# Four of five t steps of a triangular solve as block transposes on VectorE, in a delta-rule attention kernel

**Trace summary.** How to read it: one execution, slowest core, us unless ns; L and a number is a source line. 1 busy time by engine, 2 the same in 40 slices (tenths; PEclk the granted TensorE clock), 3 DMA queues, 4 the chain that set the end, 5 groups by cost and what they waited for, 6 DMA issues and landing times.

```text
span 889.1 us, 31663 instructions
## 1 busy us (share of the span) xinstructions
PE 827.0 (93%) x13800; PEld 771.4 (87%) x13800; DVE 578.7 (65%) x1116; ACT 438.0 (49%) x833; POOL 311.2 (35%) x366
## 2 busy tenths in 40 slices
PE   2788988998999898899999999999999999999998
PEld 1677877877878787679999999999999999999997
DVE  6897978898878788657616426346465835646534
ACT  5776767776767666447124124234344433334221
POOL 7785757786748472204100000000012121121220
PEclk9999999999989899899999999999999999999999
DMA  8122111111111200301000000001410100100101
GB/s 298 55 62 105 50 47 45 52 53 44 51 46 34 63 25 22 119 5 52 2 0 1 1 1 0 0 1 63 168 37 0 55 1 1 53 0 0 54 1 54
DMA packets 21681, 38.25 MB, mean 43 GB/s; under 512 B 1841, under 2 KB 15665, under 8 KB 21553
## 3 DMA queue, kind: packets, MB, share of 16 engines
q1 hardware_dynamic: 21552, 36.35, 12.5%
HBM read 31.56 MB, written 4.72 MB: 41 GB/s over the span
## 4 chain that ended last, share of the span: by engine, by line
PE 81%; DVE 6%; issue 6%; ACT 3%; POOL 2%; DMA 1%; SPq 0%; POOLq 0%; DVEq 0%; ACTq 0%
PE dense_ps L1105 16%; PE dense_ps L1107 16%; PE dense_ps L1106 16%; PE t_ps L876 4%; PE front_ps L840 4%; PE z_ps L885 4%; PE t_ps L863 3%; PE side_ps L943 2%; PE front_ps L827 2%; PE side_ps L985 2%; PE t_ps L872 1%; PE extra_ps L997 1%; PE side_ps L968 1%; PE t_ps L852 1%; DVE w_more L678 1%
## 5 line engine op out<-in xcount | busy, mean ns | idle before, releaser
L1307 POOL TENSOR_TENSOR vn_f<-vn_f 128x384 f32<-128x384 f32 x24 | 24.5, 1023 | 393.6 <-ACT vn_f L1352 393.6
L1105 PE MATMUL dense_ps<-w_spatial_pair,vn_pair 128*128 128x384 f32 x336 | 112.2, 334 | 0.0
L1106 PE MATMUL dense_ps<-w_spatial_pair,vn_pair 128*128 128x384 f32 x336 | 112.2, 334 | 0.0
L1107 PE MATMUL dense_ps<-w_spatial_pair,vn_pair 128*128 128x384 f32 x336 | 112.2, 334 | 0.0
L678 DVE TENSOR_TENSOR w_more<-t_ps,ident_band_lower 64x256 f16<-64x256 f32 x192 | 80.2, 418 | 20.9 <-PE t_ps L863 18.0
L465 ACT ACTIVATE t<-t_ps 128x512 f16<-128x512 f16 (+1 forms) x144 | 59.9, 417 | 35.4 <-PE t_ps L876 32.8
L1548 DVE TENSOR_TENSOR vn_pair<-vn_f,vn_pair 128x384 fp32r<-128x384 f32 x48 | 31.6, 661 | 58.7 <-ACT vn_pair L1314 58.7
L1105 PEld LDWEIGHTS dense_ps<-w_spatial_pair,vn_pair 128*128 128x128 f32 x336 | 63.1, 188 | 0.0
L1106 PEld LDWEIGHTS dense_ps<-w_spatial_pair,vn_pair 128*128 128x128 f32 x336 | 63.1, 188 | 0.0
L1107 PEld LDWEIGHTS dense_ps<-w_spatial_pair,vn_pair 128*128 128x128 f32 x336 | 63.1, 188 | 0.0
L1484 DVE BATCH_NORM_STATS2 stats<-v_u_f 128x6 f32<-128x512 f32 x24 | 16.6, 694 | 62.6 <-ACT v_u_f L1372 62.4
(11 more groups left out here) (228 smaller groups left out, 2648.4 us busy)
## 6 DMA issues: line engine op xcount, KB each, us to landing
qT_in<-in_q SPq DMA_DIRECT2D x24, 256.0 KB, 4.0
k_in<-in_k SPq DMA_DIRECT2D x24, 192.0 KB, 3.2
v_in<-in_v SPq DMA_DIRECT2D x24, 192.0 KB, 2.4
outT<-g_f SPq DMA_DIRECT2D x6, 576.0 KB, 3.2
w_spatial_f<-in_w_spT SPq DMA_DIRECT2D x3, 768.0 KB, 7.1
w_in_f<-in_k SPq DMA_DIRECT2D x3, 576.0 KB, 6.8
x_f<-in_k SPq DMA_DIRECT2D x3, 576.0 KB, 8.9
w_in_f<-in_w_in SPq DMA_DIRECT2D x1, 1536.0 KB, 8.0
```

What stands on the lines that cost most here:

```text
L1105: mm(out, lhs(LO), rhs(HI), start=first, stop=False)
L1106: mm(out, lhs(HI), rhs(LO), start=False, stop=False)
L1107: return mm(out, lhs(HI), rhs(HI), start=False, stop=last)
L1307: tt(ta[:, r], ta[:, r], xt[:, r], ALU.mult).then_inc(zr_full, 1)
```

**Old kernel.**

| | before |
|---|---|
| median of three runs | 886.49 us |
| span of the profiled execution | 889.1 us |
| PE busy | 827.0 us (93%), 13800 matmuls |
| VectorE (DVE) busy | 578.7 us (65%) |
| ScalarE (ACT) busy | 438.0 us (49%) |
| GpSimd (POOL) busy | 311.2 us (35%) |
| chain that ended last | PE 81%, DVE 6%, issue 6%, ACT 3%, POOL 2%, DMA 1% |

**Task.**

```python
def _attn_ref(q, k, v, beta):                     # q, k, v: (4, 8, 768, 48)
    k_n = k / (np.linalg.norm(k, axis=-1, keepdims=True) + 1e-06)
    state = np.zeros((B, H, D, D), dtype=np.float32)
    for t in range(S):
        kt, vt, bt = (k_n[:, :, t], v[:, :, t], beta[:, :, t, None])
        y[:, :, t] = np.einsum('bhd,bhde->bhe', q[:, :, t], state)
        v_old = np.einsum('bhde,bhd->bhe', state, kt)
        state = state + bt[:, :, :, None] * np.einsum('bhd,bhe->bhde', kt, vt - v_old)
    return y
# then, on x = y as (4, 768, 384):
#   h = relu(x @ w_in); u, v = halves of h; v_n = layer norm of v
#   x = (u * (w_spatial @ v_n + b_spatial)) @ w_out
#   theta = x @ w_theta; y = w_tok_r @ (x * cos theta) + w_tok_i @ (x * sin theta)
#   result = (x + y) + relu((x + y) @ w_ch)
```

**Change tried.** A block of z that is at most 32x32 can be turned over within 32x32 blocks, so for levels 0 to 3 t is written by one 32x32 block transpose of z on VectorE (128x512, f16, both in SBUF). The t steps of these levels on TensorE and their copies on ScalarE are gone; level 4 keeps both. The old half of z is added in PSUM by a matmul with the identity at every level (before, at level 4 alone), and ScalarE copies the new half of z to SBUF in place of VectorE's addition. The rest of the query is made on GpSimd, by a subtraction from a query that ScalarE has scaled in place. The order of every engine is new: the products of a unit are spread over two bodies, w of level 2 moves to the end of a unit's first body, and the loop has bodies from -5 to NU + 4 in place of -4 to NU + 2. TensorE has 402 matmuls per unit.

```diff
+        def query(u):
+            pool.wait_ge(q_high, u + 1)
+            pool.wait_ge(q_scaled, u + 1)
+            tt(kq[u % KQ][:, 1, :, 1, :], qf[u % 2][:], kq[u % KQ][:, 0, :, 1, :], ALU.subtract).then_inc(q_rest, 1)
...
             if live(g):
                 beta_rests(g)
+                query(g)
...
             copy(kq[u % KQ][:, 0, :, 1, :], qf[u % 2][:], UP).then_inc(q_high, 1)
+            copy(qf[u % 2][:], qf[u % 2][:], UP).then_inc(q_scaled, 1)
...
         def first_t(u):
-            act.wait_ge(t_prod[u % 2], turns_of(u, -1))
+            act.wait_ge(t_prod[u % 2], 2 * (u // 2) + 1)
             copy(t[u % TS][:], ta[u % 2][:, 0:H * C // 2].bitcast(F16).rearrange("p (h c) -> p h c", c=C))\
                 .then_inc(t_ready[u % 2], 1)
 
-        def turn(u, l):
-            act.wait_ge(t_prod[u % 2], turns_of(u, l))
+        def last_t(u):
+            l = NL - 1
+            act.wait_ge(t_prod[u % 2], 2 * (u // 2 + 1))
             copy(even(t[u % TS], l), odd_even(whole_(ta[u % 2]), l)[:, :, :, 0, :]).then_inc(t_ready[u % 2], 1)
+
+        def level_z(u, l):
+            act.wait_ge(z_prod[u % 2], levels_of(u, l))
+            copy(odd(z[u % ZS], l), odd_even(whole_(za[u % 2]), l)[:, :, :, 1, :]).then_inc(z_ready[u % 2], 1)
...
-        def query(u):
-            dve.wait_ge(q_high, u + 1)
-            stt(out=kq[u % KQ][:, 1, :, 1, :], in0=qf[u % 2][:], scalar=UP, in1=kq[u % KQ][:, 0, :, 1, :],
-                op0=ALU.mult, op1=ALU.subtract).then_inc(q_rest, 1)
...
-        def level_z(u, l):
-            dve.wait_ge(z_prod[u % 2], levels_of(u, l))
-            to = odd(z[u % ZS], l)
-            tt(to, odd_even(whole_(za[u % 2]), l)[:, :, :, 1, :], to, ALU.add).then_inc(z_ready[u % 2], 1)
+        def level_t(u, l):
+            dve.wait_ge(z_ready[u % 2], adds_of(u, l))
+            nc.vector.transpose(t[u % TS][:].rearrange("p h c -> p (h c)"), z[u % ZS][:].rearrange("p h c -> p (h c)"))\
+                .then_inc(t_ready[u % 2], 1)
...
         for j in bodies:
-            x, y, n, v, f, g = j, j - 1, j - 2, j - 3, j + 1, j + 2
+            f, x, y, n, v = j + 1, j, j - 1, j - 2, j - 3
             if live(y):
                 level_w(y, 2, 0)
                 level_w(y, 2, C)
+            if live(f):
+                mask(f, 1)
+            if f == 0:
+                norms(1, range(5))
             if live(n):
                 r_full(n)
-            if live(y):
-                level_z(y, 1)
             if live(n) and carries(n):
                 r_second(n)
             if live(n):
                 newton(n)
+            if live(y):
+                level_t(y, 2)
+            if y == 0:
+                norm_sums(7)
+            if live(f):
+                mask(f, 0)
+            if 0 <= f < 2:
+                norm_sums((2, 5)[f])
+            if live(n):
+                r_rests(n)
+            if live(y):
+                level_w(y, 3, 0)
             if live(x):
                 level_w(x, 0, 0)
                 level_w(x, 0, C)
-            if x == 1:
-                norms(2, (0, 1))
-            if live(n):
-                r_rests(n)
-            if live(f):
-                mask(f, 1)
-            if f == 0:
-                norms(1, range(5))
-            if f == 1:
-                norm_sums(4)
-                norm_sums(5)
+            if x == 0:
+                norm_sums(3)
             if live(y):
-                level_w(y, 3, 0)
-                level_z(y, 2)
                 level_w(y, 3, C)
-            if y == 0:
-                norms(2, (2,))
             if live(n):
                 u_rests(n)
-            if live(f):
-                mask(f, 0)
-            if f == 2:
-                norms(2, (3,))
+            if live(x):
+                level_t(x, 0)
+            if x == 0:
+                norm_sums(4)
+            if live(y):
+                level_t(y, 3)
+            if y == 0:
+                norms(2, (0, 1))
+            if live(x):
+                level_w(x, 1, 0)
+                level_w(x, 1, C)
             if live(v) and updates(v):
                 s_rests(v)
-            if live(x):
-                level_z(x, 0)
-                level_w(x, 1, 0)
-                level_w(x, 1, C)
-            if x == 1:
-                norms(2, (4,))
             if live(n):
                 y_full(n)
             if live(y):
+                level_w(y, 4, 0)
+            if live(x):
+                level_t(x, 1)
+            if x == 0:
+                norm_sums(6)
+            if live(y):
                 level_w(y, 4, C)
-                level_z(y, 3)
-                level_w(y, 4, 0)
+            if y == 0:
+                norms(2, (2, 3, 4))
             if live(n) and updates(n):
                 s_full(n)
-            if f == 0:
-                norm_sums(2)
-                norm_sums(3)
-            if live(g) and g > 0:
...
-        def level_t(u, l):
+        def last_t(u):
+            l = NL - 1
             pe.wait_ge(w_ready[u % 2], 2 * levels_of(u, l))
-            if l:
-                pe.wait_ge(z_ready[u % 2], adds_of(u, l - 1))
-            else:
-                need(pe, z_last, u - 1)
             mm(half_of(ta[u % 2], l, 0), identh[:], half_of(t[u % TS][:].rearrange("p h c -> p (h c)"), l, 0),
                start=True, stop=False, skip_group_check=True)
             for h in range(H):
@@ -878,12 +888,14 @@
             last.then_inc(t_prod[u % 2], 1)
 
         def level_z(u, l):
-            if l == NL - 1:
-                mm(half_of(za[u % 2], l, 1), identh[:], half_of(z[u % ZS][:].rearrange("p h c -> p (h c)"), l, 1),
-                   start=True, stop=False, skip_group_check=True)
+            pe.wait_ge(w_ready[u % 2], 2 * levels_of(u, l))
+            if l == 0:
+                need(pe, z_last, u - 1)
+            mm(half_of(za[u % 2], l, 1), identh[:], half_of(z[u % ZS][:].rearrange("p h c -> p (h c)"), l, 1),
+               start=True, stop=False, skip_group_check=True)
             for h in range(H):
                 last = mm(za[u % 2][:, h * C:h * C + C], w[l][:, h, :], z[u % ZS][:, h, :],
-                          start=l < NL - 1, stop=True, skip_group_check=True)
+                          start=False, stop=True, skip_group_check=True)
             last.then_inc(z_prod[u % 2], 1)
...
         for j in bodies:
-            x, y, n, f, g = j, j - 1, j - 2, j + 1, j + 2
-            if live(y):
-                level_w(y, 2)
+            g, f, x, y, n = j + 2, j + 1, j, j - 1, j - 2
             if live(n):
-                level_t(n, 4)
+                last_t(n)
             if live(n) and carries(n):
                 old_keys(n)
-            if live(x):
-                first_t(x)
+            if live(y):
+                level_z(y, 2)
             if live(n):
                 newton(n)
-                level_z(n, 4)
             if n == NU - 1:
                 values(1)
             if live(x):
-                level_w(x, 0)
-            if live(y):
-                level_t(y, 2)
+                first_t(x)
             if live(f):
-                products(f, 1)
+                products(f, 0)
             if live(n):
                 z_rests(n)
             if n == NU - 1:
                 values(1)
             if live(y):
-                level_z(y, 2)
                 level_w(y, 3)
             if live(x):
-                level_t(x, 0)
+                level_w(x, 0)
+            if live(g):
+                flip(g, 1)
             if live(n):
                 solve(n)
             if n == NU - 1:
                 values(2)
-            if live(f):
-                products(f, 0)
             if live(x):
                 level_z(x, 0)
             if live(y):
-                level_t(y, 3)
+                level_z(y, 3)
+            if live(g):
+                flip(g, 0)
             if live(n) and carries(n):
                 old_outputs(n)
             if live(x):
                 level_w(x, 1)
             if live(n):
                 outputs(n)
-            if n >= NU - 2 and live(n):
+            if live(n) and n >= NU - 2:
                 values(n - NU + 3)
-            if live(y):
-                level_z(y, 3)
-            if live(g):
-                flip(g, 1)
             if live(y):
                 level_w(y, 4)
             if live(x):
-                level_t(x, 1)
+                level_z(x, 1)
+            if live(g):
+                products(g, 1)
             if live(n) and updates(n):
                 state(n)
             if live(n):
@@ -1061,9 +1067,10 @@
             if n == NU - 2:
                 values(1)
             if live(x):
-                level_z(x, 1)
-            if live(g):
-                flip(g, 0)
+                level_w(x, 2)
+            if live(y):
+                level_z(y, 4)
```

(102 more changed lines are left out.)

**Forecast.** TensorE was taken as the bound at 14.46 us per unit; relief of 1.48 us, limited by VectorE to about 0.85 us, over 24 units gives 20 us, hence 866 us, range 846 to 886.

**Effect.** New time over old: 0.9859, so faster.

The changed kernel takes 874.70 us (870.95 to 877.67, four runs) against 885.83 us for the kernel before on the same chip: a ratio of 0.9859, 95% interval 0.9818 to 0.9901. On two other occasions it took 874.02 us (ratio 0.9907, 0.9871 to 0.9943) and 875.82 us (0.9808, 0.9767 to 0.9849); its own median stays within 2 us, and that of the kernel before moves from 882.0 to 891.5 us. So it is 0.9 to 1.9% faster. The shortest run of the kernel before beside the experiments, 879.5 us, had a mean granted TensorE clock of 0.994 and the longest, 898.8 us, one of 0.975; why the clock differs between them is not shown.

A forecast was written before the change was run, and what follows sets the result against it.

The forecast's parts named there:

- the gain of 20 us: Steady stretch of the solve: about 0.85 us gained per unit over 24 units, as the pace settles near 13.6 us.
- TensorE set the pace and the transposes relieve it: Solve's steady stretch: four t steps leave TensorE (1.92 us per unit), four identity matmuls come (0.44 us), net 1.48 us.
- VectorE comes next, and the pace settles near 13.6 us: Steady stretch: TensorE's pace falls to 12.98 us per unit, but VectorE stays near 12.6 us in order, so about 13.6 us.
- The estimate of 0.68 us for a transpose: Block transposes on VectorE: time taken from the 128x512 f16 addition, 2.72 us for four per unit.
- the way to the other side: VectorE: at 1.36 us per transpose it needs 15.3 us per unit, becomes the bound, kernel near 907 us; slower 0.16.
- VectorE's sum: VectorE per unit: 12.48 us, less 2.62 us for z additions and query rest, plus 2.72 us for transposes, near 12.6 us.
- GpSimd's new subtraction as free: GpSimd gains the query's subtraction and has room for it, being busy 30.97 of 50 us.
- the fill and drain of the pipeline: Start and end of the kernel: both stay about as they are.

**Why the prediction came true, and where its sum was off.**

The forecast was 866 us from 886.5, a range of 846 to 886, faster with 0.78. The kernel takes 874.7 us, 1.4% less than before (ratio 0.9859, 0.9818 to 0.9901). The direction and its reason hold; the gain of 20 us was too large for the medians, which lie 11 us apart. Two terms were off: the start of the pipeline, which was put at no change, and VectorE's work, in which the collision with GpSimd was missed.

- **TensorE set the pace and the transposes relieve it: shown.** With the t steps put back on TensorE and everything else as changed, the kernel took 906.6 us against 874.0, so the transposes are worth 32.6 us in this order, and TensorE is busy 47.4 of 50 us again.
- **VectorE comes next, and the pace settles near 13.6 us: shown, but the number is in part luck.** Units are 13.53 us apart, VectorE is busy 47.87 of 50 us, and the chain of waits runs from one VectorE instruction to the next. The forecast added up 12.6 us of VectorE's work per unit and allowed 1.0 us more for its fixed order, and no row priced this allowance; half of it went to VectorE's larger sum, below. The estimate of 0.68 us for a transpose was close to the 0.695 us measured, so the way to the other side (a transpose of 1.36 us, VectorE as the bound, 907 us) didn't arise.
- **VectorE's sum was mis-sized: 12.6 us per unit forecast, 47.87/50 x 13.69 = 13.1 us measured from 300 to 350 us.** (From 100 to 340 us it is 228.06/240 x 13.53 = 12.9 us.) The step that failed treated GpSimd's new subtraction as free, because GpSimd had room. That subtraction collides with one VectorE instruction, the rest of the right side (rl_pair), which then takes about 1.3 us in place of 0.54 us, and which the solve on TensorE waits for. With GpSimd's subtraction made to start behind it, and no work changed, the kernel took 865.3 us against 875.8: the collision costs 10.5 us. Not all of this is new. In the kernel before, rl_pair was lengthened too, by other instructions of GpSimd, to a mean of 0.82 us from 100 to 340 us (0.96 us in the changed kernel), but there TensorE set the pace.
- **That the fill and drain of the pipeline would stay as they are failed.** The first transpose of unit 5 comes at 100.21 us, before at 92.03: 8.2 us lost, of which the end gives back 2.7 us, so 5.5 us in the net. The loss begins at unit 0, with 3.5 us, and these are the new order's: the first transpose of unit 0 came at 28.7 us with the query back on VectorE in the new order and at 25.0 us with the same work in the old order, as in the kernel before (25.1 us). Which part of the order does it, and what makes the rest, is open. An earlier rest of the first query moved neither the first transpose (28.6 us) nor the time (875.3 us). The chain there stands at the load of the third query, which landed at 22.3 to 22.4 us in both runs, issued 3 us apart, and for which ScalarE waits in its order; another order of ScalarE's first bodies wasn't tried.
- **The sum, as an estimate.** With the 14.46 us per unit that the forecast read in the kernel before, the 18 units from 5 to 23 gain 18 x (14.46 - 13.53) = 16.7 us; less 5.5 us for start and end that is 11.2 us, where three comparisons of the changed kernel with the one before measured 8.0, 11.1 and 15.7 us. By this estimate the start is the larger part of what is missing from the forecast of 20 us, and the 10.5 us of the collision are a further gain that was there to be had. The two profiled executions alone differ by 19.9 us; the one before ran at a granted clock of 0.95 from 100 to 340 us and the one after at 0.99, and what the clock adds to the gain isn't separated.
- **Moving the query still pays.** With it back on VectorE, last in the pass, the kernel took 890.9 us, 1.0% more than before the change (ratio 1.0099, 1.0068 to 1.0130): without this move the transposes would have lost, at least with the query in that place. Its granted clock was 0.96 from 100 to 340 us, so a part of this can be the clock's.
- **The order is no side matter.** The transposes in the old order, with the query on VectorE, took 1040.0 us (ratio 1.1696): each level waits for a transpose that nothing hides, and a granted clock of 0.79 goes with it. The prediction took the order as given and had no price for it.

The main cause of the measured gain is that TensorE, which set the pace, gave four t steps per unit to VectorE, worth 32.6 us by the run with them put back; the rest of the change costs 24.6 us by the same run (906.6 against 882.0 us for the kernel before), and 10.5 us go to the collision of GpSimd with VectorE. The changed kernel runs at VectorE's pace, 13.53 us per unit.

**What to carry to other kernels.**

Before work is moved to an engine with room, look at which instructions of the next bound will run at the same time and read two operands from SBUF, and order the two engines so that the one on the path starts first: one wait was worth 10.5 us here. An instruction whose time has two values in one trace is worth a look at what the other engines run at its start. When work leaves the bound, price the pace by the second engine's row, and price the new dependency too: the same instructions took 891 us in one order and 1040 us in another, the second with a lower clock.

**What the runs showed of the hardware.**

- VectorE's subtraction with two operands in SBUF (128x384) takes 0.54 us alone, and 1.14 to 1.32 us if a GpSimd subtraction of SBUF operands began 0.2 to 0.4 us before it; in each of these cases in the changed kernel it ended 0.41 to 0.42 us after GpSimd's. If VectorE starts first, GpSimd's (128x384) takes about 1.23 in place of 0.91 us. The block transposes, with one operand in SBUF, kept a mean of 0.69 to 0.70 us in every run that has them. The Trainium skill, "SBUF — State Buffer", section "SBUF: two separate sides", says that VectorE and GpSimd share a pair of ports as an exclusive lock, which matters for a VectorE instruction with two inputs in SBUF against a GpSimd instruction that reads SBUF, and that the one who starts first holds it for the whole instruction while the other is blocked. The trace agrees: 0.54 against 1.30 us, and the end 0.41 to 0.42 us behind GpSimd's each time.
- When the levels waited for their transposes in the old order, TensorE's granted clock was 0.79 from 300 to 350 us, between its two levels of 1.2 and 2.4 GHz in the mean, against 1.00 in the changed kernel.
